# A fused gated-attention and two-MLP kernel: first gates in one pass, two x turns a gap later, splits of w1 placed differently in VectorE's and ScalarE's queues

### What is the reference?

```python
f = sigmoid(f_logit)                                   # (4, 8, 768, 48)
for t in range(768):
    state = f[t] * state + outer(k[t], v[t])           # per head, 48 x 48
    y[t] = q[t] @ state
x = y as (3072, 384)
xn = x / sqrt(mean(x*x) + 1e-6) * rms_g
h = (silu(xn @ w_gate) * (xn @ w_val)) @ w_out         # 384 -> 1536 -> 384
out = relu(h @ w_in)**2 @ w_out2                       # 384 -> 2048 -> 384
```

### What does the change do?

- The gates of units 0 and 1 take one Sigmoid pass in place of Tanh and an affine Copy; the table set of Sigmoid is loaded first, the set of Silu after the gates of unit 1.
- Unit 0's second scan stands ahead of its k product in VectorE's queue.
- x of unit 3 is turned in gap 28 in place of 27, x of unit 6 in gap 57 in place of 56.
- `gives_way(n)` looks at gaps 3n+3 and 3n+4 (before, only 3n+3). Where it holds, VectorE's split of w1 of step n is put off to step n+1, and it now stands there behind the split of h in place of ahead of the value product's multiply. By the places above it holds before for step 8 alone (slot 0), after for step 5 (slot 4; x of unit 2 is turned in gap 19) and step 8 (slot 0; x of unit 3 in gap 28).
- In steps below 6 ScalarE's Silu stands ahead of the rounding of w1, in place of behind it (steps 4 and 5, slots 3 and 4).

```diff
-        places = {2: (10, 15, 19), 3: (21, 24, 27), 4: (31, 34, 38), 5: (42, 45, 49), 6: (52, 54, 56), 7: (58, 60, 63)}
+        places = {2: (10, 15, 19), 3: (21, 24, 28), 4: (31, 34, 38), 5: (42, 45, 49), 6: (52, 54, 57), 7: (58, 60, 63)}
...
         def gives_way(n):
-            return any(at == 5 for u, at in windows(3 * n + 3))
+            return any(at == 5 for gap in (3 * n + 3, 3 * n + 4) for u, at in windows(gap))
...
             def gate_rev(u):
                 f = cols(u, REV, FWD - REV)
                 act.wait_ge(rev_loaded[u % IN], 16 * (u // IN + 1))
+                if u < LEAD:
+                    nc.scalar.activation(f, f, ACT.Sigmoid).then_inc(rev_gated, 1)
+                    return
                 nc.scalar.activation(f, f, ACT.Tanh, scale=0.5).then_inc(rev_tanh, 1)
-                act.wait_ge(rev_tanh, u + 1)
+                act.wait_ge(rev_tanh, u - LEAD + 1)
                 nc.scalar.activation(f, f, ACT.Copy, scale=0.5, bias=0.5).then_inc(rev_gated, 1)
...            (gate_fwd likewise)
-            nc.scalar.preload_act_table_set("silu_and_others")
+            nc.scalar.preload_act_table_set("sigmoid_and_others")
             gate_rev(0)
             gate_fwd(0)
             act.dma_start(gains[:], grows).then_inc(gains_loaded, 16)
             gate_rev(1)
             copy_kgn(0)
             gate_fwd(1)
+            nc.scalar.preload_act_table_set("silu_and_others")
             squares(0)
...
             for n in range(N1):
                 c, tokens, j = step(n)
-                if split_in(n) is not None:
+                if n >= NATIVE and split_in(n) is not None:
                     split_w1(split_in(n))
...
                 nc.scalar.activation(act_out[:, n % 2, 0:tokens.size], banks[GATE][:, 0:tokens.size],
                                      ACT.Silu).then_inc(act_made, 1)
+                if n < NATIVE and split_in(n) is not None:
+                    split_w1(split_in(n))
                 attention(3 * n)
...            (VectorE's queue)
             inverse(0)
+            decay_over_end(0)
             gate_k(0)
-            decay_over_end(0)
             gate_q(0)
...
             for n in range(N1):
                 c, tokens, j = step(n)
                 attention(3 * n)
-                if n > 0 and split_in(n - 1) is not None and gives_way(n - 1):
-                    split_w1(split_in(n - 1))
                 dve.wait_ge(act_made, n + 1)
                 dve.wait_ge(val_up, n + 1)
                 nc.vector.tensor_tensor(hraw[n % HS][:, LO, 0:tokens.size], banks[VAL][:, 0:tokens.size],
...
                 attention(3 * n + 1)
                 if n >= NATIVE:
                     split_h(n, tokens.size)
+                if n > 0 and split_in(n - 1) is not None and gives_way(n - 1):
+                    split_w1(split_in(n - 1))
                 attention(3 * n + 2)
                 if split_in(n) is not None and not gives_way(n):
                     split_w1(split_in(n))
```

More of the change, by code:

```diff
@@ L633, in gate_fwd @@
                 act.wait_ge(fwd_loaded[u % IN], 16 * (u // IN + 1))
+                if u < LEAD:
+                    nc.scalar.activation(f, f, ACT.Sigmoid).then_inc(fwd_gated, 1)
+                    return
                 nc.scalar.activation(f, f, ACT.Tanh, scale=0.5).then_inc(fwd_tanh, 1)
-                act.wait_ge(fwd_tanh, u + 1)
+                act.wait_ge(fwd_tanh, u - LEAD + 1)
                 nc.scalar.activation(f, f, ACT.Copy, scale=0.5, bias=0.5).then_inc(fwd_gated, 1)
```

### Where does the old version spend its time?

One profiled execution on the slowest core, in us unless ns is written; L12 is line 12 of the kernel. 1 busy time (PEld: TensorE's weight loads), 2 busy tenths in 40 slices (PEclk: granted clock), 3 DMA queues, 4 the chain that ended last, 5 costly groups with the idle time before them and its releaser, 6 DMA issues.

```text
span 930.6 us, 16705 instructions
## 1 busy us (share of the span) xinstructions
PE 922.8 (99%) x6994; PEld 767.4 (82%) x6994; DVE 504.8 (54%) x991; ACT 347.2 (37%) x623; POOL 143.5 (15%) x152
## 2 busy tenths in 40 slices
PE   8999999999999999999999999999999999999998
PEld 7998788888888888888888888888888888888887
DVE  7887777868785777677222254334343343343332
ACT  5765343324333333332233343342332332332332
POOL 1147111111220211111014431001010010010000
PEclk9999999999999999999999999999999999999999
DMA  9932321112230311200033320000100100200001
GB/s 334 342 110 73 105 93 60 59 60 93 72 105 16 137 60 60 92 1 2 1 119 102 94 92 1 35 35 1 68 1 1 69 1 0 68 1 1 35 0 37
DMA packets 27809, 61.29 MB, mean 66 GB/s; under 512 B 2641, under 2 KB 11601, under 8 KB 27729
## 3 DMA queue, kind: packets, MB, share of 16 engines
q1 hardware_dynamic: 27296, 59.88, 19.1%
q10 hardware_dynamic: 432, 0.30, 0.1%
HBM read 50.72 MB, written 9.44 MB: 65 GB/s over the span
## 4 chain that ended last, share of the span: by engine, by line
PE 95%; DVE 2%; issue 2%; DMA 1%; SPq 0%; POOL 0%; ACT 0%; POOLq 0%; DVEq 0%
PE bank L485 31%; PE bank L610 21%; PE bank L524 20%; PE bank L505 16%; PE bank L429 1%; PE bank L400 1%; PE bank L454 1%; PE bank L434 1%; PE bank L461 1%; DMA vn<-in_vt 1%; PE bank L537 0%; DVE wts L881 0%; DVE hp_raw L951 0%; DVE xs L864 0%; DVE fqk L776 0%
## 5 line engine op out<-in xcount | busy, mean ns | idle before, releaser
L485 PE MATMUL bank<-xp,wts 128*128 128x512 f32 (+1 forms) x1368 | 310.4, 378 | 0.1
L485 PEld LDWEIGHTS bank<-xp,wts 128*128 128x128 f32 x1368 | 241.7, 188 | 45.7 <-issue 0.3
L610 PE MATMUL bank<-xp,wts 128*128 128x512 f32 x864 | 211.4, 389 | 0.0
L524 PE MATMUL bank<-hp,wts 128*128 128x512 f32 x846 | 207.0, 389 | 0.0
L610 PEld LDWEIGHTS bank<-xp,wts 128*128 128x128 f32 x864 | 162.2, 188 | 33.7
L524 PEld LDWEIGHTS bank<-hp,wts 128*128 128x128 f32 x846 | 158.8, 188 | 33.0
L681 ACT CAST hp<-hp_raw 128x512 fp32r<-128x512 f32 (+1 forms) x172 | 104.3, 606 | 208.4 <-DVE hp_raw L951 120.2
L972 DVE TENSOR_TENSOR hp_raw<-act_out 128x512 f32<-128x512 f32 x96 | 80.8, 842 | 178.7 <-ACT act_out L757 178.7
L887 DVE TENSOR_TENSOR hp<-hp_raw,hp 128x512 fp32r<-128x512 f32 (+1 forms) x172 | 119.2, 693 | 93.3 <-ACT hp L681 93.1
L505 PE MATMUL bank<-hp,wts 128*128 128x512 f32 (+1 forms) x684 | 159.9, 378 | 0.0
L505 PEld LDWEIGHTS bank<-hp,wts 128*128 128x128 f32 x684 | 120.8, 188 | 22.8
(11 more groups left out here) (68 smaller groups left out, 563.6 us busy)
## 6 DMA issues: line engine op xcount, KB each, us to landing
fqk<-in_qkf SPq DMA_DIRECT2D x24, 512.0 KB, 4.9
vn<-in_vt SPq DMA_DIRECT2D x24, 288.0 KB, 5.2
wts_raw<-in_w SPq DMA_DIRECT2D x12, 576.0 KB, 11.3
fqk<-in_qkf SPq DMA_DIRECT2D x24, 260.0 KB, 4.1
fqk<-in_qkf SPq DMA_DIRECT2D x24, 256.0 KB, 3.3
wts_raw<-in_w SPq DMA_DIRECT2D x16, 384.0 KB, 3.5
x2d<-x2s SPq DMA_DIRECT2D x6, 768.0 KB, 4.7
xp_raw<-x2d SPq DMA_DIRECT2D x6, 768.0 KB, 4.4
```

The costliest lines, as they stand in the source:

```text
L485: mm = nc.tensor.matmul(banks[bank][:, 0:tokens.size], wts[:, slot, wpart, bass.ts(t, P)], xp[c % 2][:, xpart, t, tokens], start=(i == 0), ...
L524: mm = nc.tensor.matmul(banks[ACC2[t]][:], wts[:, 2 * j + 1, wpart, bass.ts(t, P)], hp[(N1 + m) % HS][:, hpart, :], start=(j == 0 and i == 0),
L610: mm = nc.tensor.matmul(banks[UP2[m % 4]][:], wts[:, 2 * j, wpart, bass.ts(t, P)], xp[g % 2][:, xpart, t, :], start=(i == 0), stop=(i == 3 ...
```

### How long did it take before?

| | |
|---|---|
| median of 3 runs | 935.62 us (935.08 to 936.38) |
| the profiled execution | 934.78 us, span of its trace 930.6 us |
| TensorE matmul busy | 922.8 us (99% of the span) |
| TensorE weight load busy | 767.4 us (82%) |
| VectorE busy | 504.8 us (54%) |
| ScalarE busy | 347.2 us (37%) |
| GpSimd busy | 143.5 us (15%) |
| chain that ended last | PE 95%, DVE 2%, issue 2%, DMA 1% |
| granted TensorE clock | full in all 40 slices |

### Faster or slower?

New time over old: 1.0019, so close to no change.

The changed kernel takes 937.27 us (936.37 to 938.92, 14 runs) where the kernel before took 935.62 us (935.08 to 936.93, 14 runs): ratio 1.0019, 95% interval 1.0011 to 1.0027, so 1.0 to 2.5 us slower. Five of the changed kernel's 14 executions had a mean granted TensorE clock of 0.998 and spans of 934.0 to 934.3 us; the nine at 1.0 had spans of 932.5 to 933.4 us and a median time of 936.95 us, and why the five differ is open. The profiled executions, both at 1.0, have spans of 932.7 and 930.6 us.

What follows compares the result with a forecast made beforehand. TensorE, busy for 99% of the span at full clock, was taken as the bound, any new early wait paid in full. Terms 1.4 + 0.7 - 0.6 = 1.5 us more gave 937.1 us, range 935.0 to 939.0.

Steps and rivals of the forecast that it cites:

- The put-off splits: Slots 4 and 0, splits behind the next step's multiply, x and h splits: step 7 starts 1.4 us later, slot 0's 0.7.
- The x of unit 6 a gap later: Unit 6's normed x, turned a gap later: gives back 0.6 us of TensorE's wait.
- The start: One-pass gates and earlier second scan: gain about 0.1 us, since unit 0's state product still waits for v.
- The rival's price: VectorE's backlog runs down sooner, splits end before TensorE asks: 934.0 us; no chance of its own given.
- the 1.6 us that the prediction set down as removable: Removed TensorE waits in the first 100 us, all that is left if the splits end in time: 934.0 us.
- Silu first: Silu ahead of the rounding of w1: removes TensorE's single wait of 0.6 us for Silu.
- Unit 3's x a gap later: Unit 3's normed x: wait removed, about 0.9 us with unit 6's; gain included in slot 0's 0.7 us later.

### Why was the prediction right in its time, and where its steps missed?

The prediction was 937.1 us, in a range of 935.0 to 939.0 us, and 937.27 us was measured. The main cause of the slowdown is the one that it named: two splits of w1 that had no slack were put behind three other VectorE instructions of the next step, and TensorE waited for both. With the put-off taken out of the changed kernel the time was 935.36 us, and the put-off alone in the kernel before made 937.93 us out of 935.33 us. That the total came within 0.2 us is in part luck: for the profiled pair the terms sum to 2.1 us more, where 1.5 had been forecast, the start was off by more than any other term, and the executions of the changed kernel scatter from 936.37 to 938.92 us.

**The put-off splits: right, and close in both sizes.** It reckoned that step 7's gate product would start 1.4 us later, after the multiply, the x split and the h split. In the profile it started 1.91 us later, of which 0.66 us were lost before the first feed-forward product; from there to step 7 it took 21.63 us against 20.38 us before, so 1.25 us more. For slot 0 it reckoned 0.7 us, and step 7 to step 10 took 14.14 us against 13.47 us, 0.67 us more (0.54 us more than the 13.60 us of the changed kernel with no split put off). TensorE's rows in the changed kernel show it: 1.90 us idle ahead of the gate product at 39.62 us, slot 4's split done at 39.56 us. The Trainium skill, on its page "PSUM — Partial Sum Buffer", section "Engine vs sequencer instructions", says that the queues of VectorE, ScalarE and GpSimd are strict FIFO. The trace agrees: slot 4's split ran behind the h split in the order of the program, although its rounded half had been there since 32.9 us.

**The x of unit 6 a gap later: right in kind, 0.44 us and not 0.6.** Its wait of 0.58 us is gone, and from step 10 to the steady stretch the kernel took 56.27 us where it took 56.71. From step 10 to the end of the trace the three profiled kernels with this x a gap later took 878.94 to 879.03 us, and the five with it in its old gap 879.34 to 879.42 us.

**The start: wrong in sign.** The prediction had 0.1 us gained by gates in one pass and the second scan ahead of the k product. In the four profiled kernels with the new start as it stands the first feed-forward product began at 17.78 to 18.25 us, and in the three with the old start at 17.33 to 17.55 us. The step that failed is that the landing of v was taken as given: the prediction had unit 0's state product wait for v, as it does, but v let it go at 10.97 to 11.43 us in those four and at 10.55 to 10.94 us in those three. The timeline of the changed kernel:

```profile
7.49 0.67 DVE L812 TENSOR_TENSOR fqk<-fqk 128x512 f32<-128x512 f32 x1
8.30 0.63 PE L414 MATMUL bank<-ident,fqk 128*128 128x128 f32 x4 [1.97 <-DVE fqk L812]
8.77 1.28 PE L385 MATMUL bank<-ones 128*128 128x128 f32 x10
9.98 0.69 PE L400 MATMUL bank<-fqk 64*64 64x64 f32 x32
...
10.81 0.88 DVE L838 TENSOR_TENSOR att<-bank,causal 64x256 f32<-64x256 f32 x2 [0.92 <-PE bank L400]
...
11.18 0.68 PE L454 MATMUL bank<-vn,kgn 64*64 64x48 f32 x32 [0.51 <-DMA vn<-in_vt]
```

and of the kernel before:

```profile
7.61 0.63 PE L414 MATMUL bank<-ident,fqk 128*128 128x128 f32 x4 [0.95 <-DVE fqk L802]
8.08 1.28 PE L385 MATMUL bank<-ones 128*128 128x128 f32 x10
9.54 0.69 PE L400 MATMUL bank<-fqk 64*64 64x64 f32 x32 [0.19 <-DVE fqk L797]
...
10.55 0.68 PE L454 MATMUL bank<-vn,kgn 64*64 64x48 f32 x32 [0.31 <-DMA vn<-in_vt]
...
10.56 0.88 DVE L828 TENSOR_TENSOR att<-bank,causal 64x256 f32<-64x256 f32 x2
```

The reordering did move work, and not the way it was meant. The scores (L400) have their q early, at 8.75 us, but in TensorE's queue they stand behind the turn of k (L414) and the filler products (L385). The turn came 0.69 us later, so the scores came 0.44 us later and the mask 0.25 us later. But TensorE was then through with the scores at 10.67 us and waited another 0.51 us for v (L454, 11.18 us against 10.55), and in all four of those kernels with the new start the first feed-forward product began 6.79 to 6.82 us after this state product. So it is v that set the start here. With the new start, but the transfer of the norm gains issued behind unit 1's first gate, TensorE had no wait for v (10.61 us) and the first product began at 17.52 us, within the range of the old start: with v there in time the new start neither gained nor lost anything that one profile can show. Why v landed later stays open. The start's cost is read from the traces and isn't settled by the times: with the new start alone the median was 935.54 us, its interval from 0.7 us faster to 1.0 us slower.

**The second table load is free here.** It takes 1.28 us, from 10.11 us on in the changed kernel, and ScalarE's next work, the squares, starts at 14.52 us. The Trainium skill, "ScalarE: Activation LUTs", section "What ACT_TABLE_LOAD costs", gives about 1283 ns for the load and about 1380 ns for a drain with it; the row agrees on the first, and the second would fit into the same gap.

**The rival's price was wrong.** The prediction held that, if the splits came in time, the removed waits would bring the time to 934.0 us. With no split put off the time was 935.36 us, equal to before. The step that failed is that each removed wait was counted as a gain. Of the 1.6 us that the prediction set down as removable, only the 0.44 us of unit 6 was worth anything as long as no split was put off:

- *Silu first.* With it alone the wait of 0.62 us for Silu vanished and one of 0.67 us for slot 4's split came ahead of step 7; first product to step 7 stayed at 20.38 us. VectorE sets this stretch: from the mask at 26.93 us to the end of slot 4's split its rows in the kernel before show no wait. Its busy time from 27 to 53 us in the kernel before (columns: length, then busy us and instruction count of PE, PEld, DVE, ACT, POOL, then clock, DMA share, GB/s):

```profile
27.00:53.00 26.00, 24.95 (x356) 23.75 (x348) 25.02 (x44) 19.22 (x38) 6.78 (x8) 1.00 0.82 295
```

  VectorE is busy for 25.02 of 26 us, as full as TensorE, while over the whole span it is at 54%. The stretch from first product to step 7 had the same 20.37 to 20.40 us in all six profiled kernels that kept slot 4's split in its step, whatever else was changed.
- *Unit 3's x a gap later.* Its wait of 0.29 us at the turn is gone, but step 10 is the first step that multiplies this x. With no split put off that gate product waited 0.76 us for the x split, and step 7 to step 10 took 13.60 us against 13.47. The prediction looked at who waits for the turn and not at who waits for its result.
- *The start* cost some tenths, as above, which ate the 0.44 us of unit 6.

With the splits put off it was otherwise. The put-off alone made first product to step 7 22.06 us long and step 7 to step 10 14.57 us; the changed kernel took 21.63 and 14.14 us, 0.43 us less in each. In the first stretch this fits Silu's earlier place (with the put-off alone VectorE's x split waited 0.34 us for ScalarE's rounding of x, and in the changed kernel it didn't), and in the second unit 3's later x, though neither was measured by itself beside a put-off split. So the same removed waits were worth nothing in one order of VectorE's queue and, by these traces, up to 0.43 us each in the other.

The wrong start hardly showed in the total, since it is small beside the put-off splits: with the profiles' numbers the sum is 0.66 + 1.25 + 0.67 - 0.44 = 2.1 us for this pair of executions, where the medians differ by 1.65 us.

### What carries over to other kernels?

Before an instruction is put off in an in-order queue, compare its end with the start of its consumer: both splits here ended within 0.1 us of the product that reads them, so with three instructions put ahead of them TensorE paid 1.23 and 0.54 us. Judge an engine by the stretch where the change acts: VectorE's 54% over the span hid 25.0 busy us of 26, and there a wait of 0.62 us taken from TensorE came back as one of 0.67 us. When an operand is made later to spare one wait, look for its first reader.
